# Logits read where they are summed, a place added by TensorE, and first rows in two banks, between two expert layers

**Profile.** How to read it: one execution, slowest core, us unless ns; L and a number is a source line. 1 busy time by engine, 2 the same in 40 slices (tenths; PEclk the granted TensorE clock), 3 DMA queues, 4 the chain that set the end, 5 groups by cost and what they waited for, 6 DMA issues and landing times.

```text
span 640.9 us, 11515 instructions
## 1 busy us (share of the span) xinstructions
PE 619.8 (97%) x4392; PEld 482.7 (75%) x4392; DVE 361.4 (56%) x1136; ACT 295.2 (46%) x538; POOL 147.0 (23%) x152
## 2 busy tenths in 40 slices
PE   6999999999999999888999999999999899999997
PEld 3777777777767766367898989898899777777774
DVE  6876777677777776886868778786512220000000
ACT  5877777777776766541525344352212111111111
POOL 5330303031322911210110101010333123333201
PEclk9999999999999999999999999999999999999999
DMA  8937936455464100372534435373897859999970
GB/s 180 238 85 178 206 79 156 101 133 124 108 188 98 47 11 1 114 272 84 207 145 144 157 132 196 123 266 109 281 338 275 286 192 332 350 336 356 337 276 20
DMA packets 73393, 116.38 MB, mean 182 GB/s; under 512 B 33799, under 2 KB 37161, under 8 KB 73058
## 3 DMA queue, kind: packets, MB, share of 16 engines
q1 hardware_dynamic: 68738, 106.75, 54.5%
q0 software_dynamic: 4016, 8.80, 4.0%
q10 hardware_dynamic: 576, 0.01, 0.0%
HBM read 87.76 MB, written 12.23 MB: 156 GB/s over the span
## 4 chain that ended last, share of the span: by engine, by line
PE 87%; issue 5%; DVE 3%; DMA 2%; ACT 1%; POOL 1%; SPq 0%; POOLq 0%; DVEq 0%
PE psB L1061 12%; PE psB L1075 12%; PE psB L353 10%; PE psB L338 9%; PE psB L1796 9%; PE psB L1811 9%; PE psA L323 6%; PE psA L325 5%; PE psB L368 2%; PE psA L997 1%; PE psB L1096 1%; PE psB L281 1%; DMA q_in<-in_q 1%; PE psB L1972 1%; DMA xg<-x_scratch,sidx 1%
## 5 line engine op out<-in xcount | busy, mean ns | idle before, releaser
L474 DVE TENSOR_REDUCE mx<-psA 128x1 f32<-128x768 f32 x96 | 91.8, 956 | 52.1 <-PE psA L325 50.3
L542 ACT ACTIVATE prob<-psA,ebi,esc 128x768 f32<-128x768 f32 x96 | 95.2, 992 | 23.8 <-DVE ebi L419 19.4
L1061 PE MATMUL psB<-xgT,w 128*128 128x192 f32 x512 | 91.4, 331 | 0.3 <-ACT xgT L1159 0.3
L1075 PE MATMUL psB<-hT,w 128*128 128x192 f32 x512 | 88.2, 329 | 0.0
L1061 PEld LDWEIGHTS psB<-xgT,w 128*128 128x128 f32 x512 | 82.5, 190 | 6.6 <-issue 6.2
L1075 PEld LDWEIGHTS psB<-hT,w 128*128 128x128 f32 x512 | 82.7, 190 | 0.3
L338 PE MATMUL psB<-cst,prob 128*128 128x128 f32 x576 | 78.8, 273 | 0.2
L323 PE MATMUL psA<-kH,qT 128*128 128x384 f32 x192 | 74.3, 387 | 2.8 <-ACT kB L581 1.6
L338 PEld LDWEIGHTS psB<-cst,prob 128*128 128x128 f32 x576 | 66.9, 140 | 5.1 <-DVE pT L487 1.5
L353 PE MATMUL psB<-pT,v_in 128*64 128x384 f32 x360 | 68.0, 499 | 0.0
L593 ACT COPY pT<-psB 128x512 f32<-128x512 f32 x96 | 55.9, 583 | 25.4 <-PE psB L338 24.8
(11 more groups left out here) (283 smaller groups left out, 877.7 us busy)
## 6 DMA issues: line engine op xcount, KB each, us to landing
w<-in_moe_w SPq DMA_DIRECT2D x34, 2048.0 KB
kH<-hi SPq DMA_DIRECT2D x30, 192.0 KB
q_in<-in_q SPq DMA_DIRECT2D x16, 192.0 KB, 4.1
k_in<-in_k SPq DMA_DIRECT2D x16, 192.0 KB, 4.3
v_in<-in_v SPq DMA_DIRECT2D x8, 384.0 KB, 3.7
x_scratch<-x_of_batch SPq DMA_DIRECT2D x2, 1536.0 KB, 6.9
x_scratch<-x SPq DMA_DIRECT2D x8, 384.0 KB
qT<-hi SPq DMA_DIRECT2D x15, 192.0 KB
```

The lines of the kernel that those rows point to most:

```text
L474: nc.vector.tensor_reduce(mx[:, u:u + 1], psS[u % 2][:, :, 0:HALF], AX.XY, ALU.max).then_inc(s_dv, 1)
L542: nc.scalar.activation(prob[:, u % 2, :, :], psS[u % 2][:, :, 0:HALF], ACT.Exp, bias=ebi[:, u:u + 1], scale=esc[:, u:u + 1], accum_out=den ...
L1061: ins = nc.tensor.matmul(ps[:, (f % 2) * CAP:(f % 2 + 1) * CAP], w1[:, k % 2, d, f * P:(f + 1) * P], xgT[:, k % 2, d, :], start=d == 0, st ...
L1075: ins = nc.tensor.matmul(ps[:, (d % 2) * CAP:(d % 2 + 1) * CAP], w2[:, k % 2, f, d * P:(d + 1) * P], hT[:, k % 2, f, :], start=f == 0, sto ...
```

**Starting point.**

| what | before |
|---|---|
| time, median of 3 runs | 647.49 us (643.18 to 648.61) |
| the profiled execution's own time | 642.92 us |
| its span | 640.9 us, 11515 instructions |
| granted TensorE clock, mean | 0.998 of full speed |
| PE busy | 619.8 us (97%) |
| DVE busy | 361.4 us (56%) |
| ACT busy | 295.2 us (46%) |
| DMA over the span | 116.38 MB, mean 182 GB/s |
| the sixteen matmuls of L1675 (last rows) on the chain | 2.07 us, from 509.58 us |
| chain that ended last, by engine | PE 87%, issue 5%, DVE 3%, DMA 2%, ACT 1%, POOL 1% |

**Reference program.**

```python
def _moe2_ref(x, w_skip, w_gate, w1, w2):
    do_compute = x @ w_skip > 0
    out = x.copy()
    xc = x[do_compute]
    logits = xc @ w_gate
    e_idx = np.argmax(logits, axis=1)
    probs = softmax(logits)
    gate_w = probs[np.arange(len(xc)), e_idx]
    for e in range(E):
        mask = e_idx == e
        h = np.maximum(xc[mask] @ w1[e], 0.0)
        y[mask] = gate_w[mask, None] * (h @ w2[e])
    out[do_compute] = xc + y
    return out
```

**Patch.** The logits of the last batch are read where they lie in PSUM, without a copy. The subtraction `low` comes after the product `O2`. The first place of an expert (1536 e) is no longer added by VectorE: it stands in the first row of a bf16 constant, `placeb`, that is summed into the counts by a matmul with ones. That matmul and the one for the tokens counted so far take all blocks of a batch at once. The first tile's rows are turned into two PSUM banks, 256 columns each, with a semaphore for each, ScalarE copies them one after the other, and `hidden(0)` begins on the first and waits for the second ahead of its third matmul.

```diff
--- before.py
+++ after.py
@@ -1448,21 +1448,21 @@
                                               ALU.add))
         else:
             dve.wait_ge(K["s_ll"], 1)
-            link(dve, nc.vector.tensor_copy(lg[:, 0:n, :], K["psLog"].rearrange("p (i n) -> p i n", n=NW)))
-        l8 = lg[:, 0:n, 0:E]
+
+        la = lg[:, 0:n, :] if i0 + n < NI else K["psLog"].rearrange("p (i n) -> p i n", n=NW)
+        l8 = la[:, :, 0:E]
         link(dve, pick(nc, dve, link, l8, cst[0:HT, C_TIE:C_TIE + E], best[:, 0:n], tmp[:, 0:n, :], top[:, 0:n],
                        hot[:, 0:n, :]))
+        link(dve, nc.vector.tensor_scalar(comp[:, 0:n], la[:, :, E], 0.0, None, ALU.is_gt))
+        nc.vector.tensor_tensor(O2[:, 0:n, :], hot[:, 0:n, :], comp[:, 0:n].unsqueeze(2).to_broadcast(sh),
+                                ALU.mult).then_inc(s_o2, 1)
         nc.vector.tensor_tensor(low[:, 0:n, :], l8, best[:, 0:n].unsqueeze(2).to_broadcast(sh),
                                 ALU.subtract).then_inc(s_d, 1)
-        link(dve, nc.vector.tensor_scalar(comp[:, 0:n], lg[:, 0:n, E], 0.0, None, ALU.is_gt))
-        nc.vector.tensor_tensor(O2[:, 0:n, :], hot[:, 0:n, :], comp[:, 0:n].unsqueeze(2).to_broadcast(sh),
-                                ALU.mult).then_inc(s_o2, 1)
 
         link(dve, nc.vector.tensor_scalar(top[:, 0:n], comp[:, 0:n], -float(OOB), float(OOB), ALU.mult, ALU.add))
         dve.wait_ge(s_pp, b + 1)
         link(dve, nc.vector.tensor_tensor(tmp[:, 0:n, :], psP[0:HT, 0:n * E].rearrange("p (i e) -> p i e", e=E),
-                                          cst[0:HT, C_EN:C_EN + E].unsqueeze(1).to_broadcast(sh), ALU.add))
-        link(dve, nc.vector.tensor_tensor(tmp[:, 0:n, :], tmp[:, 0:n, :], O2[:, 0:n, :], ALU.mult))
+                                          O2[:, 0:n, :], ALU.mult))
         link(dve, nc.vector.tensor_reduce(pos[:, 0:n], tmp[:, 0:n, :], AX.X, ALU.add))
         link(dve, nc.vector.tensor_tensor(posf[:, 0:n], pos[:, 0:n], top[:, 0:n], ALU.add))
         if i0 + n == NI:
@@ -1533,9 +1533,11 @@
 
         nc.tensor.matmul(psP[0:HT, 0:n * E], K["strictb"][0:HT, 0:HT], Of, start=True, stop=False,
                          skip_group_check=True)
-        for i in range(n):
-            nc.tensor.matmul(psP[0:HT, i * E:(i + 1) * E], K["onesb"][0:HT, 0:HT], cumb[:, :], start=False,
-                             stop=False, skip_group_check=True)
+
+        for t in (cumb, K["placeb"]):
+            nc.tensor.matmul(psP[0:HT, 0:n * E].rearrange("p (i e) -> p i e", e=E), K["onesb"][0:HT, 0:HT],
+                             t[0:HT, :].unsqueeze(1).to_broadcast([HT, n, E]), start=False, stop=False,
+                             skip_group_check=True)
         for k in range(1, n):
             ins = nc.tensor.matmul(psP[0:HT, k * E:n * E], K["onesb"][0:HT, 0:HT], Of[:, 0:(n - k) * E], start=False,
                                    stop=k == n - 1, skip_group_check=True)
@@ -1576,6 +1578,9 @@
     recs, xg, hT, xgT, cst, tabi = K["recs"], K["xg"], K["hT"], K["xgT"], K["cst"], K["tabi"]
     w1, w2, s_w1, s_w2 = K["w1"], K["w2"], K["s_w1"], K["s_w2"]
     psT, psH, psY = K["psA"][0], K["psB"][0:2], K["psB"][2:4]
+
+    psT0 = [psT[:, 0, 0:2 * P], K["psA"][1][:, 0, 0:2 * P]]
+    s_t0, s_tc0 = sem("first_tile_half_turned"), sem("first_tile_half_copied")
     ob = sb("ob", [P, 2, DM], F32)
     NR = 4
     HALVES, COLS = (slice(0, Q), slice(Q, P)), (slice(0, DM // 2), slice(DM // 2, DM))
@@ -1664,17 +1669,18 @@
     def first_rows(pe, pieces):
         pe.wait_ge(s_ge, 16)
         for k in pieces:
-            nc.tensor.matmul(psT[:, 0, k * P:(k + 1) * P], xg[:, 0, k * P:(k + 1) * P], cst[:, C_ID:C_ID + P],
-                             start=k == 0, stop=False, skip_group_check=True)
+            nc.tensor.matmul(psT0[k // 2][:, k % 2 * P:(k % 2 + 1) * P], xg[:, 0, k * P:(k + 1) * P],
+                             cst[:, C_ID:C_ID + P], start=k % 2 == 0, stop=False, skip_group_check=True)
 
     def last_rows(pe):
         pe.wait_ge(K["s_sel"], 1)
         pe.wait_ge(K["s_e"], K["rows_out"])
         for k in range(KD):
             for i in range(2):
-                ins = nc.tensor.matmul(psT[:, 0, k * P:(k + 1) * P], K["x1"][:, NI - 2 + i, k * P:(k + 1) * P],
+                ins = nc.tensor.matmul(psT0[k // 2][:, k % 2 * P:(k % 2 + 1) * P], K["x1"][:, NI - 2 + i, k * P:(k + 1) * P],
                                        K["sel"][:, i, :], start=False, stop=i == 1, skip_group_check=True)
-        ins.then_inc(s_t, 1)
+            if k % 2:
+                ins.then_inc((s_t0, s_t)[k // 2], 1)
 
     K.update(first_gather=first_gather, first_rows=first_rows)
 
@@ -1770,7 +1776,7 @@
         def hidden(t):
             k2 = E + t
             pe.wait_ge(s_w1[k2 % 2], 16 * (k2 // 2 + 1))
-            pe.wait_ge(s_tc, t + 1)
+            pe.wait_ge(*((s_tc, t + 1) if t else (s_tc0, 1)))
             if t >= E:
 
                 for q in range(2):
@@ -1793,6 +1799,8 @@
                     pe.wait_ge(s_hr, 2 * (t - 1) + q + 1)
                 for f in range(4):
                     for k in range(KD):
+                        if t == 0 and q == 0 and f == 0 and k == 2:
+                            pe.wait_ge(s_tc, 1)
                         ins = nc.tensor.matmul(psH[q][:, f * P:(f + 1) * P],
                                                w1[:, k2 % 2, k, (4 * q + f) * P:(4 * q + f + 1) * P],
                                                xT[:, t % 2, k, :], start=k == 0, stop=k == KD - 1)
@@ -1842,6 +1850,12 @@
 
     def scalar(act):
         def copy(t):
+            if t == 0:
+                for n, (turned, copied) in enumerate(((s_t0, s_tc0), (s_t, s_tc))):
+                    act.wait_ge(turned, 1)
+                    nc.scalar.copy(xT[:, 0, 2 * n:2 * n + 2, :], psT0[n].rearrange("p (k n) -> p k n", k=2)
+                                   ).then_inc(copied, 1)
+                return
             act.wait_ge(s_t, t + 1)
             if t >= E:
                 nc.scalar.copy(xT[:, t % 2, :, 0:Q].rearrange("p (r c) n -> p c r n", r=2),
@@ -1929,6 +1943,8 @@
         K["iota"] = sb("iota", [P, CAP], F16)
         K["tokb"] = sb("tokb", [P, NJ], F16)
         K["selE"] = sb("selE", [P, E], F16)
+
+        K["placeb"] = sb("placeb", [P, E], BF16)
         K["strict2"] = sb("strict2", [P, P], BF16)
         s_const = sem("const_loaded")
         K["s_const"], K["s_rest"] = s_const, sem("other_consts_loaded")
@@ -1964,6 +1980,7 @@
             nc.vector.tensor_copy(K["iota"][:, :], cst[:, C_IOTA:C_IOTA + CAP])
             nc.vector.tensor_copy(K["tokb"][:, :], cst[:, C_TOK:C_TOK + NJ])
             nc.vector.tensor_copy(K["selE"][:, :], cst[:, C_SEL:C_SEL + E])
+            nc.vector.tensor_copy(K["placeb"][:, :], cst[:, C_EN:C_EN + E])
 
         K["prepare"] = prepare
         def warm(ps, n):
@@ -2089,7 +2106,7 @@
     e = np.arange(E)
     c[:, C_LT:C_LT + 64] = (e[None, :] <= e[:, None]).reshape(1, 64)
     c[:, C_END:C_END + NT2] = np.arange(NT2)
-    c[:, C_EN:C_EN + E] = N * e
+    c[0, C_EN:C_EN + E] = N * e
     j = np.arange(NJ)[None, :]
     token = j // NC_ * S + i[:, None] * NC_ + j % NC_
     c[:, C_TOK:C_IOTA] = token
```

**Predicted.** The prediction took a serial chain between the two expert layers, not throughput, as the bound. Savings of 0.40, 0.08, 0.3 and 0.42 us summed to 1.2 us; the forecast was 645.8 us, range 641.5 to 648.2 us.

**Outcome.** The kernel needs nearly the same time, 0.37% less.

The kernel takes 643.03 us in the median of 22 runs (641.08 to 645.00), the kernel before 644.37 us in 22 runs (642.06 to 649.11). The ratio is 0.9963 with an interval of 0.9946 to 0.9981: faster, and by less than 1%. The means are 642.88 and 644.92 us, so 2.04 us less. The upper end went furthest: six of the 22 runs of before lie above 646.5 us, none of the runs after. Without these six the mean of before is 643.81 us, and the difference 0.93 us: about half of the 2.04 us comes from the long runs.

What follows compares the result with a forecast made beforehand.

Steps and rivals of the forecast that it cites:

- a serial chain bounds it and no throughput: Between the two expert layers: small VectorE operations, sixteen matmuls, one copy and its wait set the time; saving 1.2 us.
- A copy and an addition fewer: Last batch's chain: logits' copy and addition of the expert's first place go, 0.18 us each plus 0.02 hand-over, 0.40 us.
- the reordered subtraction: Last batch's chain: subtraction moved behind the one-hot product; it cost 0.17 us, counted as 0.08 us saved.
- reading the logits straight out of PSUM: Last batch's chain: comparison and reduction from PSUM might cost a little more; part of the case for 649 us.
- Ten matmuls into two in the first batch: First batch's counting, where TensorE is the chain: 0.42 us becomes about 0.1, so 0.3 us saved.
- The halves: First tile's copy before the second layer: shorter second half-copy and matmuls running beneath it, 0.42 us saved in all.
- The copy's part: First tile's second half-copy: about 0.37 us, as a 96x256 copy takes, instead of 0.59.
- The products' part: Start of the second layer's hidden product: two matmuls of 0.115 us run beneath the second half-copy.
- That TensorE never waits again behind the join: Behind the last chain: no further TensorE wait in the part covered, so the saved 1.2 us should reach the end.
- the strongest way to the other side: Second layer: weights land no earlier, gain turns into waits, and PSUM reads cost more: 649 us; no separate chance given.
- The 645.8 us: Whole kernel's predicted time, range 641.5 to 648.2 us; chance of within 1% put at 0.91.

**Why the prediction was right or wrong.**

The main cause of the outcome is that the chain from the last logits to the second layer's first product by its second weights (w2) is shorter by 1.21 us (0.51 up to the sixteen matmuls that add the last rows, 0.70 behind them), and the counting in the first batch by 0.35 us. These 1.56 us reach the end in the trace, where TensorE waits for nothing behind them. The timed difference, 2.04 us between the means of 22 runs each and 1.34 us between the medians, is of that size; the ratio was 0.9963 (0.9946 to 0.9981). The stretches are shown one by one in the traces; that the timed difference is their sum is not, since without the six runs of before above 646.5 us the means are 0.93 us apart.

**What bounds the join.** It was said that a serial chain bounds it and no throughput. That was right, and it was shown part by part. With the logits' copy and the block-wise counting put back, the last chain took 3.37 us instead of 3.10 and the first batch's counting 0.91 instead of 0.51. With one copy of 128x512 put back, the stretch from the end of the sixteen matmuls to the first w2 product took 8.13 us again instead of 7.43.

**The VectorE operations.** A copy and an addition fewer were counted as 0.20 us each, and the reordered subtraction as 0.08. Together 0.48, measured 0.51. It was feared that reading the logits straight out of PSUM costs a little more. It cost nothing: the first reduction takes 0.18 us from either memory. Ten matmuls into two in the first batch were counted as 0.3 us and measured as 0.35.

**The halves: the term that was mis-sized.** It was said that the second half-copy is shorter by 0.22 us and that two matmuls of 0.115 us run beneath it, put down as 0.42 us in all, though 0.22 and 0.23 are 0.45. Measured: 0.70. The copy's part held: with both halves awaited before the first product the stretch was 7.93 us, 0.20 us under the 8.13. The products' part was taken by half. The code issues 32 products for a tile's hidden layer, and the chain counts 64 instructions in 7.14 us: a float32 product is two instructions here, and two products take 0.45 us, not 0.23. With one product beneath the copy the stretch was 7.64 us, between 7.93 with none and 7.43 with two. The 0.05 us that are left of the 0.70 go with the hand-over behind the copy, which took 0.14 us with nothing beneath it, 0.04 with one product, and 0.01 with two. On the price of a product the Trainium skill, page "FP8 and Floating Point Precision", section "TensorE Precision Notes", says that true float32 goes through the array in four passes. An estimate by that page, four times 128 columns at 2.4 GHz, is 0.213 us for a product; the trace has 0.223 (7.14 us over 32).

**Two banks.** The Trainium skill, page "PSUM — Partial Sum Buffer", section "PSUM bank collisions raise a hardware error", says that two engines must not touch one bank in the same partitions at once, even at different bytes. By that, ScalarE's first half-copy can lie under TensorE's second half only because the halves are in two banks. No run here shows it: halves in one bank were not tried.

**That TensorE never waits again behind the join.** This step failed, though not in the executions that were profiled before and after. It was read from one execution, and read as if it had slack. The second tile needs its own chain: the record, its scatter, the load of the records, and the gather of the rows. That gather shares the DMA engines with a weights' load, which SyncE issues once the first hidden product has ended and its five loads of records are issued. Nine executions with the full clock up to there give this, by two rows of each timeline (times in us):

| kernel | second tile's gather issued | weights' load issued | TensorE's wait |
|---|---|---|---|
| before | 518.33 | 519.81 | none |
| before, second execution | 518.99 | 520.58 | none |
| after | 517.42 | 517.69 | none |
| first product waits for both halves | 519.27 | 519.74 | none |
| one product beneath the copy | 518.90 | 520.10 | none |
| one bank and one copy again, second execution | 518.35 | 519.48 | none |
| last rows left out of the first tile | 519.90 | 519.93 | 4.5 us |
| logits' copy and block-wise counting put back | 520.87 | 520.77 | 3.5 us |
| kernel before with idle-time matmuls in TensorE's gaps | 520.27 | 519.72 | 2.5 us |

With the gather 0.27 us or more ahead of the load there is no wait; with it 0.03 us ahead, or behind the load, there is one of 2.5 to 4.5 us. No execution lies between 0.03 and 0.27. The transfers themselves, in the view of the DMA queues (packets, MB, share of the 16 engines; q0 carries the gathers, q1 the loads), for 519 to 520 us of after and for 522 to 523 us of the kernel with two parts put back:

```profile
q0 software_dynamic: 44, 0.18, 73.9%
q14 instruction: 1, 0.01, 7.2%
q1 hardware_dynamic: 1, 0.00, 1.0%
```

```profile
q1 hardware_dynamic: 25, 0.10, 57.5%
```

In after the gather has the engines almost to itself. In the other kernel, 1.1 to 2.1 us behind the gather's issue, only the load moves; the gather's first packets come between 525 and 526 us, and it lands 7.3 us after its issue. Where no load was under way, in an execution whose TensorE had fallen to the lower clock and so released the load late, the gathers landed in 3.7 us. The Trainium skill, page "DMA: Bandwidth & Descriptors", section "Issuing engines are not separate DMA queues", says that transfers of all issuing engines run on the same 16 DMA engines and interleave. The trace agrees, with 3.7 against 7.3 us, and from 526 to 527 us of the kernel with two parts put back both move, the load with 48.0% and the gather with 47.3%; for some 4 us before that the load went alone.

Where the hidden product ends last, as in the two executions profiled before and after, the change moves this race against the kernel. After the last logits the record is written 0.51 us earlier (508.91 minus 505.08, against 510.31 minus 505.97), but the end of the hidden product, which releases the load, comes 1.21 us earlier. That alone is 0.7 us off the gather's lead over the load. The two profiled executions have 1.48 and 0.27 us; the remaining 0.5 us come from the scatter, from whose issue to the records' load it took 4.51 us in the first and 5.00 in the second. From there to the gather both took 2.53. In the three executions that waited, the weights' load followed SyncE's last load of records by 0.04 or 0.05 us, and the first w2 product had begun 2.6, 1.4 and 0.2 us before: in the first two at least, the records held up the gather and the weights' load alike, and a hidden product that ends sooner brings only TensorE's own need forward. This is where the strongest way to the other side lay: the prediction looked for it in weights that land late, and it is the second tile's rows that can.

The first tile has such a race too. TensorE turns its earlier rows while VectorE works on the last logits. In the kernel before, TensorE then still waited 0.7 us for VectorE, in both executions, and in the kernel after 0.4 us. In three of the seven executions of the kernel after and its variants TensorE waited 0.3, 0.4 and 0.7 us for the gather of these rows instead, and the chain from the last logits was longer by 0.00, 0.06 and 0.33 us. The shorter VectorE chain hides less of a late gather.

**The 645.8 us.** The measured 643.03 lies in the range of 641.5 to 648.2 us, which also holds the 644.37 us of the kernel before: that it was hit says nothing on the mechanism. The difference was forecast as 1.2 us. The point was 2.8 us too high, since the median of the first three runs of before, 647.49 us, is 3.1 us above that of 22 runs.

**What stays open.** Why the halves alone made the timed kernel no faster (ratio 1.0024, 1.0000 to 1.0048, with 6 of 12 runs above 646.5 us), while the whole change did make it faster, isn't settled. Nor do the runs show the halves' 0.70 us from the other side: the whole change without the halves had a median of 642.72 us in 12 runs, the whole change 643.03. Where the hidden product ends last, the gather's lead shrinks by 0.7 us in both, so the lead alone doesn't order them. In the two executions that had the gather behind the load, the load of the records took 3.7 us instead of 1.7, and that may fall differently in each kernel; no run isolates it. Nor is it shown which of the two troubles, the late gather or the fallen clock, made the six runs of before above 646.5 us, or that the change removes them: filling TensorE's gaps in the kernel before left such runs in place (6 of 12).

**What to carry to other kernels.**

A wait that one trace shows as zero can be a race won by a quarter of a microsecond. Before shortening one of two chains that meet, look up when the other one arrives, and what the faster one will release against it. Price a product by the instructions that it becomes: divide a group's time by the products in the code, not by the count in the row. Where a saving is smaller than the scatter between runs, measure the length of its stretch, which repeated to 0.01 us where the clock was full and the same waits stood in it, and use the timed runs only to see that nothing larger happened beside it.

**What the runs showed that was not expected.**

- TensorE's clock fell behind short waits alone in some executions. With one bank and one copy again it was 1.2 GHz (granted clock 0.50) from 512 to 522 us, behind waits of 0.3, 0.7 and 0.7 us, and 4.5 us were lost; another execution of the same kernel kept 2.4 GHz. With the halves alone in the kernel before it was 0.50 from 511 to 517 us, behind waits of 0.3 and 0.7 us. Both executions of the kernel before kept 2.4 GHz, with waits of 0.3, 0.7, 0.9 and 0.8 us.
- A wait of 4.5 us for the second tile cost more than itself: the windows from 527 to 531 us of the kernel without the last rows have a granted clock of 0.57, and its w2 instructions took 0.72 us each instead of 0.43. With the gaps of the kernel before filled it was 0.51 from 529 to 532 us, behind a wait of 2.5 us. After the wait of 3.5 us in the kernel with two parts put back, the granted clock from 528 to 532 us was 1.00.
- The load of 128 records of 12 bytes landed in 1.7 us in most executions and in about 3.7 us in two, and both of those waited for the second tile.
